# Row maxima turned by one transpose and negated on VectorE, and half copies of q high and k high made by on-chip transfers

### What does this kernel compute?

```python
q_n, k_n = rmsnorm(q, g_q), rmsnorm(k, g_k)
scores = matmul(q_n, k_n.T) / sqrt(64)
scores = scores - max(scores, axis=-1)
attn = exp(scores); attn = attn / (sum(attn) + 1e-9)
x = matmul(attn, v)                       # to [1792, 768]
x = relu(x @ w_in) ** 2 @ w_out           # dense block
e = argmax(x @ w_gate)                    # one expert a token
out = gate * sigmoid * (relu(x @ w1[e]) @ w2[e])
```

### Which lines change?

The four transposes of one column of maxima each, into row 0 of `turn`, become one transpose of all four columns, into rows 0 to 3. `set_shift` moves from ScalarE to VectorE: row t of the four is multiplied by a mask that is -1 in block t and 0 elsewhere, so that the four rows of `q_ml` together carry what row 0 carried. The mask is made once on GpSimd. The two on-chip copies of high halves (`high_q_again` on ScalarE, `copy_k` on VectorE) become transfers within SBUF issued by SP. On VectorE the sums of squares move from the end of the step to between `max_half(m + 2, 0)` and `low_q`; on ScalarE `square(m + 5)` stays at the end of the step.

```diff
...
         msq = [asb(f"msq{r}", [QP, 2, TB]) for r in range(2)]
         rrms = [asb(f"rrms{r}", [QP, 2, TB]) for r in range(2)]
+        minus_one_at = asb("minus_one_at", [TB, TB, QP])
+
         q_hh = [asb(f"q_hh{r}", [P, S], F32R) for r in range(3)]
         k_hl = [asb(f"k_hl{r}", [P, S], F32R) for r in range(3)]
...
                 if there(u, m + 6) and not (isinstance(u, int) and m == FIRST):
                     load_qk(u, m + 6)
+                if there(u, m + 3):
+                    copy_halves(u, m + 3)
                 if there(u, m + 1):
                     load_v(u, m + 1)
...
                         sp.wait_ge(fill_set, 2)
                     sp.dma_start(sorted_rows[e * N:e * N + BT].rearrange("(j p) c -> p j c", p=P),
                                  empty_row[:].unsqueeze(1).broadcast_to([P, 2, ROW])).then_inc(filled, 16)
+
+            def copy_halves(u, m):
+
+                i, r = 6 * u + m, m % 3
+                sp.wait_ge(q_high, i + 1)
+                if behind(u, m, 3):
+                    sp.wait_ge(scored, 2 * i - 4)
+                sp.dma_start(q_hh[r][D:P].bitcast(F32), q_hh[r][0:D].bitcast(F32)).then_inc(q_copied[r], 16)
+                sp.wait_ge(k_high, i + 1)
+                sp.dma_start(k_hl[r][0:D].bitcast(F32), k_oh[r][D:P].bitcast(F32)).then_inc(k_copied[r], 16)
             def load_qk(u, m):
                 i, r = 6 * u + m, m % 3
...
             pool.affine_select(out=ident[:], in_=ident[:], compare_op=ALU.not_equal, fill=1.0, base=0,
                                pattern=[[-1, P]], channel_multiplier=1).then_inc(ident_set, 1)
             pool.memset(neg_half[:], -0.5).then_inc(ident_set, 1)
+            pool.memset(minus_one_at[:], 0.0).then_inc(mask_set, 1)
+            pool.wait_ge(mask_set, 1)
+            pool.affine_select(out=minus_one_at[:], in_=minus_one_at[:], compare_op=ALU.not_equal, fill=-1.0, base=0,
+                               pattern=[[-1, TB], [0, QP]], channel_multiplier=1).then_inc(mask_set, 1)
             for r in range(2):
                 pool.memset(v_ones[r][:, :, half(r)[1]], 1.0).then_inc(ones_set, 1)
             pool.memset(ones_c[:], 1.0).then_inc(tri_set, 1)
...
                     act.wait_ge(weighed, i - 2)
                 act.activation(prob[r][:, 2 * c:2 * c + 2], score[:, 2 * c:2 * c + 2], ACT.Exp).then_inc(exped, 1)
-            def set_shift(u, m):
-                i, r = 6 * u + m, m % 3
-                act.wait_ge(max_turned, i + 1)
-                if isinstance(u, int) and m == 0:
-                    act.wait_ge(const_set, 6)
-                act.activation(q_ml[r][0:1], turn[0:1], ACT.Copy, scale=-1.0).then_inc(shift_set, 1)
-
             def high_q(u, m):
                 i, r = 6 * u + m, m % 3
                 act.wait_ge(turned, i + 1)
...
                 if isinstance(u, int) and m == 0:
                     act.wait_ge(const_set, 6)
                 act.copy(k_oh[r][D:P], turn[D:P]).then_inc(k_high, 1)
-
-            def high_q_again(u, m):
-                i, r = 6 * u + m, m % 3
-                act.wait_ge(q_high, i + 1)
-                act.copy(q_hh[r][D:P], q_hh[r][0:D].bitcast(F32)).then_inc(q_copied, 1)
             def read_head(u, m):
                 i = 6 * u + m
...
                     read_head(u, m - 2)
                 if there(u, m):
                     exp_half(u, m, 0)
-                if there(u, m + 1):
-                    set_shift(u, m + 1)
                 if there(u, m):
                     exp_half(u, m, 1)
                 if there(u, m + 3):
                     high_q(u, m + 3)
                     high_k(u, m + 3)
-                    high_q_again(u, m + 3)
                 if there(u, m + 5) and not filling(u, m):
                     square(u, m + 5)
                 n, phase = finishing(u, m)
...
                     dve.wait_ge(inv_rms, i - 1)
                 dve.tensor_scalar(msq[r][:], ssq[r][:], 1.0 / D, EPS_RMS, ALU.mult, ALU.add).then_inc(mean_sq, 1)
+            def set_shift(u, m):
+                i, r = 6 * u + m, m % 3
+                dve.wait_ge(max_turned, i + 1)
+                if isinstance(u, int) and m == 0:
+                    dve.wait_ge(const_set, 6)
+                    dve.wait_ge(mask_set, 2)
+                dve.tensor_tensor(q_ml[r][0:TB].rearrange("p (t q) -> p t q", t=TB), turn[0:TB, 0:QP].unsqueeze(1).broadcast_to([TB, TB, QP]),
+                                  minus_one_at[:], ALU.mult).then_inc(shift_set, 1)
+
             def max_half(u, m, c):
                 i, r = 6 * u + m, m % 3
                 dve.wait_ge(rough, 2 * i + c + 1)
...
                 i, r = 6 * u + m, m % 3
                 dve.wait_ge(k_high, i + 1)
                 dve.tensor_tensor(k_hl[r][D:P], turn[D:P], k_oh[r][D:P].bitcast(F32), ALU.subtract).then_inc(k_low, 1)
-
-            def copy_k(u, m):
-                r = m % 3
-                dve.tensor_copy(k_hl[r][0:D], k_oh[r][D:P].bitcast(F32)).then_inc(k_copied, 1)
             def invert(n, part):
                 cols = slice(part * QP, part * QP + QP)
...
                 n, phase = finishing(u, m)
                 if n is not None and 1 <= phase <= TB:
                     invert(n, phase - 1)
+                if there(u, m + 1):
+                    set_shift(u, m + 1)
                 if there(u, m + 2):
                     max_half(u, m + 2, 0)
+                if there(u, m + 5) and not filling(u, m):
+                    sums_of_squares(u, m + 5)
                 if there(u, m + 3):
                     low_q(u, m + 3)
                     low_k(u, m + 3)
                 if there(u, m + 2):
                     max_half(u, m + 2, 1)
-                if there(u, m + 3):
-                    copy_k(u, m + 3)
-                if there(u, m + 5) and not filling(u, m):
-                    sums_of_squares(u, m + 5)
                 if m == FIRST + 1:
                     set_gain()
             over_heads(dve, step)
...
             def rough_half(u, m, c):
                 i, r = 6 * u + m, m % 3
                 if c == 0:
-                    pe.wait_ge(q_copied, i + 1)
-                    pe.wait_ge(k_copied, i + 1)
+                    pe.wait_ge(q_copied[r], 16 * (2 * u + m // 3 + 1))
+                    pe.wait_ge(k_copied[r], 16 * (2 * u + m // 3 + 1))
+                    pe.wait_ge(k_low, i + 1)
                 if c == 1 or behind(u, m, 1):
                     pe.wait_ge(row_max, 2 * i + c)
                 for t in range(2 * c, 2 * c + 2):
...
                     pe.wait_ge(k_low, i + 2)
                 elif isinstance(u, int):
                     pe.wait_ge(k_low, HEADS)
-                for t in range(TB):
-                    mm = pe.transpose(turn[0:1, t * QP:(t + 1) * QP], maxima[r][:, t:t + 1], ident[0:QP, 0:QP])
-                mm.then_inc(max_turned, 1)
+                pe.transpose(turn[0:TB, 0:QP], maxima[r][:], ident[0:QP, 0:QP]).then_inc(max_turned, 1)
             def score_half(u, m, c):
                 i, r = 6 * u + m, m % 3
```

More of the change, by code:

```diff
@@ L68, in attention_moe_kernel @@
         const_set = sem("const_set")
+        mask_set = sem("mask_set")
         ones_set = sem("ones_set")
@@ L87, in attention_moe_kernel @@
         shift_set = sem("shift_set")
-        q_copied = sem("q_copied")
-        k_copied = sem("k_copied")
+        q_copied = [sem(f"q_copied{r}") for r in range(3)]
+        k_copied = [sem(f"k_copied{r}") for r in range(3)]
         scored = sem("scored")
```

### Where does the old version spend its time?

How to read it: one execution, slowest core, us unless ns; L and a number is a source line. 1 busy time by engine, 2 the same in 40 slices (tenths; PEclk the granted TensorE clock), 3 DMA queues, 4 the chain that set the end, 5 groups by cost and what they waited for, 6 DMA issues and landing times.

```text
span 1218.9 us, 19540 instructions
## 1 busy us (share of the span) xinstructions
PE 1170.1 (96%) x6502; PEld 1027.6 (84%) x6502; DVE 653.2 (54%) x978; ACT 651.5 (53%) x1047; POOL 524.0 (43%) x380
## 2 busy tenths in 40 slices
PE   5999999999999999999999999994999999999997
PEld 3666666666799999999999999994999999999997
DVE  6778888887355446454645442324443444334443
ACT  4888888888544435544444433332544455444544
POOL 5444554454245424453444412231455444454443
PEclk9999999999999999999999999995999999999999
DMA  2253222212333323324233423333566656676654
GB/s 69 72 187 111 56 56 56 56 51 81 111 107 105 110 98 105 104 85 168 77 103 103 160 93 104 104 124 98 192 224 232 214 175 214 207 232 232 216 195 168
DMA packets 181885, 160.22 MB, mean 131 GB/s; under 512 B 31600, under 2 KB 156016, under 8 KB 181840
## 3 DMA queue, kind: packets, MB, share of 16 engines
q1 hardware_dynamic: 178960, 148.01, 38.0%
q0 software_dynamic: 2880, 11.63, 2.5%
HBM read 141.65 MB, written 19.72 MB: 132 GB/s over the span
## 4 chain that ended last, share of the span: by engine, by line
PE 88%; POOL 4%; issue 2%; DVE 2%; ACT 2%; DMA 1%; SPq 0%; POOLq 0%; ACTq 0%; DVEq 0%
PE banks L1092 12%; PE banks L1129 10%; PE banks L1131 10%; PE banks L1130 10%; PE banks L1188 6%; PE banks L1195 6%; PE banks L1192 6%; PE banks L1261 4%; PE banks L1263 4%; PE banks L1262 4%; PE banks L1052 3%; PE banks L1077 3%; PE banks L1078 3%; POOL wout_lo L484 2%; PE banks L1064 2%
## 5 line engine op out<-in xcount | busy, mean ns | idle before, releaser
L484 POOL TENSOR_TENSOR wout_lo<-w_raw,wout_hi 128x768 fp32r<-128x768 f32 x145 | 268.2, 1854 | 445.4 <-ACT wout_hi L643 441.8
L643 ACT CAST wout_hi<-w_raw 128x768 fp32r<-128x768 f32 x146 | 121.7, 834 | 120.6 <-PE banks L1263 77.6
L826 DVE TENSOR_TENSOR win_lo<-w_raw,win_hi 128x768 fp32r<-128x768 f32 x147 | 151.9, 1034 | 30.7 <-ACT win_hi L637 23.6
L1092 PE MATMUL banks<-prob,v_ones 112*128 112x448 f32 x384 | 167.6, 541 | 0.7 <-ACT even_raw L589 0.7
L1188 PE MATMUL banks<-g_hi,wout_lo 128*128 128x448 f32 x384 | 144.0, 375 | 0.3 <-DVE g_lo L835 0.3
L833 DVE TENSOR_TENSOR g_raw<-g_raw 128x448 f32<-128x448 f32 x64 | 54.0, 844 | 166.8 <-ACT g_raw L654 166.7
L1129 PE MATMUL banks<-xhi,win_lo 128*128 128x448 f32 (+1 forms) x384 | 141.1, 367 | 1.1 <-DVE logits L878 1.1
L1195 PE MATMUL banks<-g_hi,wout_hi 128*128 128x448 f32 x384 | 141.9, 369 | 0.0
L1192 PE MATMUL banks<-g_lo,wout_hi 128*128 128x448 f32 x384 | 141.9, 369 | 0.0
L1130 PE MATMUL banks<-xlo,win_hi 128*128 128x448 f32 (+1 forms) x384 | 140.4, 366 | 0.0
L1131 PE MATMUL banks<-xhi,win_hi 128*128 128x448 f32 (+1 forms) x384 | 140.4, 366 | 0.0
(11 more groups left out here) (146 smaller groups left out, 2365.1 us busy)
## 6 DMA issues: line engine op xcount, KB each, us to landing
w_raw<-in_moe_w_dram SPq DMA_DIRECT2D x168, 384.0 KB, 3.7
w_raw<-in_moe_w_in_dram SPq DMA_DIRECT2D x64, 384.0 KB, 3.9
w_raw<-in_moe_w_out_dram SPq DMA_DIRECT2D x64, 384.0 KB, 4.5
xrow<-sorted_rows SPq DMA_DIRECT2D x11, 772.0 KB, 6.4
sorted_rows<-empty_row SPq DMA_DIRECT2D x8, 772.0 KB, 4.2
qk_raw<-in_q_dram SPq DMA_DIRECT2D x48, 112.0 KB, 2.4
qk_raw<-in_k_dram SPq DMA_DIRECT2D x48, 112.0 KB, 2.2
v_ones<-in_v_dram SPq DMA_DIRECT2D x48, 112.0 KB, 2.5
```

The costliest lines, as they stand in the source:

```text
L484: pool.tensor_tensor(wout_lo[c % 2][:], w_raw[c % RAW][:, 1], wout_hi[c % 2][:].bitcast(F32), ALU.subtract).then_inc(w_out_low, 1)
L826: dve.tensor_tensor(win_lo[c % 2][:], w_raw[c % RAW][:, 0], win_hi[c % 2][:].bitcast(F32), ALU.subtract).then_inc(w_in_low, 1)
L1092: mm = pe.matmul(weigh, v_ones[r][:, t], prob[m % 3][:, t], start=(t == 0), stop=(t == TB - 1))
```

### What were the times without the change?

| what | value |
|---|---|
| median of 3 runs | 1221.91 us (1221.6 to 1223.14) |
| the profiled execution | 1220.9 us, its span 1218.9 us |
| busy over the span | PE 96%, DVE 54%, ACT 53%, POOL 43% |
| busy from 150 to 200 us, inside the attention | PE 50.00, DVE 42.21, ACT 41.77, POOL 24.83 us; granted clock 1.00 |
| mean of `set_shift` (L563, ACT) | 530 ns |
| mean of `high_k` (L576, ACT) | 529 ns |
| mean of `high_q_again` (L581, ACT) | 562 ns |
| mean of `copy_k` (L795, DVE) | 435 ns |
| mean of the scaling of the sums (L771, DVE) | 172 ns |
| mean of `low_k` (L791, DVE) | 627 ns |
| mean of `invert` (L801, DVE), in four steps of six | 848 ns |
| median landing of a load of q or k, 112 KB | 2.4 and 2.2 us |

### Did it help?

The edit cost 4.2% of the run time.

| | before | after |
|---|---|---|
| median | 1222.05 us (1221.6 to 1223.14, 4 runs) | 1273.33 us (1270.83 to 1275.36, 4 runs) |
| ratio | | 1.0417, 95% interval 1.0397 to 1.0438 |
| profiled execution, its span | 1220.9, 1218.9 us | 1275.36, 1273.2 us |

The changed kernel is 51 us slower. The step of the pipeline is where it went. The start of `turn_maxima` moves from 17.73 us for the first head to 310.44 us for the last before, and from 18.52 to 362.92 us after: 292.71 against 344.40 us, so 51.7 of the 54.3 us by which the two spans differ lie between the first and the last head.

The account below looks back on a forecast made before the run. The prediction took a closed loop of waits across VectorE, ScalarE and TensorE as the bound: 1.3 us more in each of 43 steps, 56 us, with up to 1 us for the mask and about 1 given back; 1277 us, range 1262 to 1290.

Parts of the forecast that it names:

- The cause: VectorE's sums of head m+5 wait for ScalarE's square; low_q, low_k and second maxima queue behind: 1.3 us more a step.
- The sum: Attention loop: 5.8 us from turn_head through the maxima, then the way back to turn_head; 7.4 to 7.6 us against 6.22.
- The two small terms: Outside the repeating steps: the mask costs up to 1 us at the start, the last steps give back about 1.
- The invert ahead of the shift: On VectorE between maxima and turn_head: an invert of 0.85 us ahead of the shift makes that way about 1.8 us.
- The gain that was there: On TensorE, one transpose of the maxima for four: 0.23 us a head gained if nothing else held TensorE up.
- The transfers off the path: Half-copy transfers start some 4 us ahead of their use and land in some 2.3, so they cost no time.

### Why was the prediction right, and which of its terms were off?

The prediction said that VectorE's sums would wait for ScalarE's square, with everything behind them in VectorE's order, so that a step would take 7.4 to 7.6 us instead of 6.22, and that the kernel would become slower by 55 us, to 1277 us (1262 to 1290). It measured 1273.33 us against 1222.05, a ratio of 1.0417. The mechanism was right; several of its terms were off in size.

**The cause.** VectorE works through its instructions in the order written. The change put the sums of squares of head m+5 ahead of `low_q` of head m+3, while ScalarE's square, which the sums read, still stands behind `high_q` and `high_k` of the same step. So VectorE stood idle before the sums for 76.4 us between 20 and 340 us, against 1.3 us from 20 to 300 us before the change, with `low_q`, `low_k` and the second maxima behind it, and TensorE's next turn of the maxima waits for those. A step took 7.44 us on average instead of 6.23. This is the main cause of the slowdown, and it is shown from both sides: with the square alone moved ahead of `high_q` the changed kernel took 1210.16 us, and with the sums alone put back to the end of the step 1210.87 us, both 62 to 63 us less than the changed kernel and about 12 us less than the kernel before. The Trainium skill, page "Perfetto Trace Analysis", section "Tensor Engine Instruction (MATMUL, LD_WEIGHTS)", says in a note that ScalarE, VectorE and GpSimd are strict first in, first out. This trace agrees: `high_q` had ended at 198.94 us, and `low_q` started at 201.11 us, right behind the sums.

**The sum.** The prediction added up the loop from one start of `turn_head` to the end of the second maxima as 5.8 us; measured 202.47 + 1.09 - 197.73 = 5.83. It gave 1.6 us from there to the next `turn_head`; measured 197.73 - (195.14 + 1.09) = 1.50, because TensorE turned the maxima 0.06 us after they were ready and not 0.3, while from there to `turn_head` it took 1.44 and not 1.3. It took the step as 7.4 to 7.6 us; the shortest take 7.32 and those of a repeating six 7.35, 7.36, 7.41, 7.43, 7.52 and 7.57. Over the 43 steps that have a square the mean is 7.44 us against 6.23 before, so 1.21 us a step and not 1.3: 52 us, and not 56. That term is 4 us too large, about as much as the forecast lay above the measurement. The two small terms were off as well: it allowed up to 1 us for the mask at the start and about 1 us back at the end; the first turn of the maxima came 0.8 us later (18.52 against 17.73 us; that the mask is the reason was not shown), and the last three steps gave back 0.3 us (17.99 against 18.28).

**The invert ahead of the shift.** The prediction charged 0.2 us to the four steps of six in which the reciprocal (L810, the invert) runs on VectorE ahead of the shift (L783). That term fails. In two of the four the start of `turn_head` (L1050) comes 1.54 us after the turn of the maxima (L1073, 211.31 to 212.85 us), in the other two 1.44 us, as in the shortest steps, which have no reciprocal. Where it comes 1.54 us after, the product between the two, which does not need the shift, starts 0.1 us late as well. The four took 7.52, 7.35, 7.36 and 7.43 us, 7.41 on average, and the two without it 7.41 and 7.57. With the maxima turned by four transposes and negated on ScalarE again, so that no shift stands behind a reciprocal, three of six repeating steps still took 7.51 to 7.57 us. The longest step of the six belongs to GpSimd: its work on a finished pair (L484) pushes the normalisation of the next head (L471) behind it, and `turn_head` then starts 205.33 - 203.70 = 1.63 us after the turn of the maxima in the step below (7.61 us), and 1.58 or 1.59 us in those of 7.57. Timeline of the changed kernel:

```profile
202.75 1.13 POOL L484 TENSOR_TENSOR xlo<-x_full,xhi 128x448 f32 x1
...
203.84 1.05 POOL L471 TENSOR_TENSOR qk_n<-qk_raw,rrms 112x512 f32<-112x512 f32 x1
...
204.96 0.14 PEld L1050 LDWEIGHTS banks<-ident,qk_n 112*128 112x128 f32 x1 [0.19 <-POOL qk_n L471]
205.33 0.55 PE L1050 MATMUL banks<-ident,qk_n 112*128 112x112 f32 x4
...
211.29 0.85 DVE L810 RECIPROCAL sums<-sums 128x112 f32<-128x112 f32 x1
211.31 0.26 PE L1073 MATMUL banks<-ident,maxima 112*4 112x112 f32 x1 [1.14 <-DVE maxima L791]
212.06 0.55 DVE L783 TENSOR_TENSOR q_ml<-banks,minus_one_at 4x448 fp32r<-4x448 f32 x1
212.85 0.55 PE L1050 MATMUL banks<-ident,qk_n 112*128 112x112 f32 x4
```

**The gain that was there.** It priced one transpose in place of four at 0.23 us a head. With the wait removed the steps take 5.94 us, so the gain is 6.23 - 5.94 = 0.29 us: the next product starts 202.94 - 202.91 = 0.03 us after the single transpose, where it started 0.31 us after the first of the four before the change. The time it named for a kernel without the wait, 1211 us, was nearly that of the kernel with the square moved, 1210.16 us.

**The transfers off the path.** It held that the transfers land in time. The copy of k high was issued at 199.57 us and such a transfer lands in 2.3 us (median), and the product that reads it started at 204.08 us. With the two copies made by ScalarE and VectorE as before, the changed kernel took 1343.55 us, 70 us more and not less. They do help: they take 0.56 us of copying out from between `high_k` and the square, and a copy from between the maxima and the rough product. The work on the maxima is not the cause either: with the four transposes and the negation on ScalarE as before, the changed kernel took 1276.38 us, so the loss stayed.

### What carries over to other kernels?

When an instruction is moved forward on an in-order engine to fill idle time, find its producer and where that one stands in its own engine's order: idle time that ends with one operation of another engine cannot be filled by work that needs a later operation of that engine. Here consumer and producer had to stand in matching places, both moved forward (1210.16 us) or both at the end of the step (1210.87 us), and then the rest of the change was worth 12 us instead of costing 51. The ranges of these two (1208.91 to 1210.5 and 1209.71 to 1212.72 us) overlap, so no gain from moving the sums forward is shown even with the square ahead of them; the steps took 5.94 us with both forward and 5.93 to 6.16 us with both at the end. A busy share does not warn of this (after the change every engine was less busy than before in the attention); writing down the closed loop of waits and adding up its rows does.

### What did the runs show of the hardware that was not expected?

**TensorE's clock fell with short gaps.** In the changed kernel with the half copies made by ScalarE and VectorE again, TensorE's idle times of 1.60 and 0.56 us within a step were followed by a stretch at a granted clock of 0.50, or 1.2 GHz, and over the first 436 us the granted clock was 0.89. The changed kernel, idle for about 1.1 us once in 7.4, kept 1.00 from 60 us on. Only from 30 to 35 us, where TensorE was busy for 2.88 of 5.00 us, did it have 0.71, and 0.95 in the 5 us after; that step took 8.84 us. From the first to the last turn of the maxima the kernel with the copies undone took 436.06 - 18.29 = 417.8 us, 73.4 more than the changed kernel's 344.4. Had its 43 steps all taken the 8.22 us of the shortest, that would be 43 x (8.22 - 7.44) = 34 us; the other 39 are what steps took above 8.22 us. How much of those 39 is the lower clock was not shown by a run of its own. The Trainium skill, page "TensorE: Matmul & The Clock Gate", section "What's actually happening", describes a gate that sets the clock by how busy the engine has recently been, 1.2 GHz when idle and 2.4 GHz when busy; the two levels agree with the 1.00 and 0.50 here.

**A VectorE copy waits out a GpSimd instruction.** The copy of k high within SBUF on VectorE took 0.38 or 0.39 us in 43 of the 48 steps of the kernel before and 0.89 or 0.90 us in the other five. Its timeline shows one copy alone and one that meets a multiply of GpSimd:

```profile
166.00 0.38 DVE L795 CAST k_hl<-k_oh 64x448 fp32r<-64x448 f32 x1
...
171.82 1.04 POOL L452 TENSOR_TENSOR qk_n<-qk_raw,rrms 112x512 f32<-112x512 f32 x1
172.22 0.90 DVE L795 CAST k_hl<-k_oh 64x448 fp32r<-64x448 f32 x1
```

The copy that began under GpSimd's multiply ended at 173.12 us, 0.26 us after it (172.86). In the kernel with the transfers undone the two met in 43 of 48 steps (one copy ran from 205.38 to 206.14 us, GpSimd's multiply from 204.85 to 205.89, so it ended 0.25 us later), and the copy's median rose to 0.68 us. Not every GpSimd instruction did this: the first copy of the kernel before took 0.39 us (12.17 to 12.56 us) beside GpSimd's power over 112x8 elements, which the trace puts at 10.85 to 12.60 us. The Trainium skill, page "SBUF — State Buffer", section "SBUF: two separate sides", states that VectorE and GpSimd share a pair of ports, which a VectorE instruction that needs them (an fp32 copy within SBUF is one) or a GpSimd instruction holds to its end while the other blocks; these rows agree.
